# First expert's rows turned block by block, with search steps, ties and low parts in another order

### Which function is being tuned?

```python
def _attn_ref(r, k, v, w, u):                       # state: 48 x 48 for each batch and head
    for t in range(S):
        cur = np.einsum('bhd,bhe->bhde', u[None] * kt, vt)
        y[:, :, t] = np.einsum('bhd,bhde->bhe', rt, state + cur)
        state = w[None, :, :, None] * state + np.einsum('bhd,bhe->bhde', kt, vt)

def _moe_ref(x, domain_probs, w1, w2):              # N, D, E, F = 3072, 384, 4, 1024
    p = domain_probs / (domain_probs.sum(-1, keepdims=True) + 1e-09)
    for e in range(E):
        h = np.maximum(x @ w1[e], 0.0)
        out += p[:, e:e + 1] * (h @ w2[e])

def _moe2_ref(x, w_gate, w1, w2):                   # N, D, E, F = 3072, 384, 8, 1024
    cap = N // E
    logits = x @ w_gate
    order = np.argsort(-logits.flatten())
    for idx in order:                               # best pair first
        tok, e = (int(idx) // E, int(idx) % E)
        if assigned[tok] >= 0 or counts[e] >= cap:
            continue
        assigned[tok] = e
        counts[e] += 1
    for e in range(E):
        mask = assigned == e
        h = np.maximum(x[mask] @ w1[e], 0.0)
        out[mask] = h @ w2[e]

def reference(**kwargs):                            # r, k, v: 4 x 8 x 768 x 48
    x = attention; x = _moe_ref(x, ...); return _moe2_ref(x, ...)
```

### What does the change do?

The first expert's rows get a semaphore for each block of 128, and the nine transposes go block by block. Their high parts are written by ScalarE as before; their low parts are made by VectorE from PSUM (`first_rows`), without ScalarE's second copy and GpSimd's subtraction. Two more search pieces of the second list stand ahead of these transposes, and the steps behind them stand at other parts of the products. In the second round the ties, ranks, numbers and search steps of the third list stand at earlier parts. VectorE's third round (`third_round`) has each low part one place ahead of the old order; the first stands ahead of `place`. Places in the third expert's round move by a part or two.

```diff
@@
 r_e = sem("r_e")
 g_in = sem("g_in")
+g_one = [sem(f"g_one{b}") for b in range(QB)]
 g_t = sem("g_t")
 g_full = sem("g_full")
 g_lo = sem("g_lo")
@@
         weights(0, f)
     eng.wait_ge(x2_out, OUT2)
     for c in range(KC):
-        rows(0, c)
+        eng.wait_ge(g_t, c + 1)
+        eng.activation(xs_hi[:, c, 0:CAP], ps[:, (6, 4, 5)[c], 0:CAP], ACT.Copy).then_inc(g_full, 1)
     slot(0)
     with eng.Fori(1, E2 - 1) as s:
         slot(s)
@@
         then_dma(*ticks, (r_idx, s + 1), *([] if isinstance(s, int) and s == 0 else [(g_t, s * KC)]))
         for b in range(QB):
             eng.indirect_dma_start(out=xg[:, b, :], out_offset=None, in_=x2_rows,
-                                   in_offset=bass.IndirectOffsetOnAxis(ap=idx[:, s, b:b + 1], axis=0)).then_inc(g_in, 16)
+                                   in_offset=bass.IndirectOffsetOnAxis(ap=idx[:, s, b:b + 1], axis=0)).then_inc(g_one[b] if s == 0 else g_in, 16)
     def rows(s, c):
         eng.wait_ge(g_full, s * KC + (c + 1))
@@
     weights(0, 0)
     gather(0, [(x2_out, OUT2)])
-    weights(0, 1)
-    for c in range(KC):
-        rows(0, c)
-    for f in range(2, LOOK):
+    for f in range(1, LOOK):
         weights(0, f)
     for s in range(E2):
         slot(s)
@@
         eng.scalar_tensor_tensor(out=h_lo[:, f % SLOTS, 0:CAP], in0=ps[:, 4 + f % SLOTS, 0:CAP], scalar=0.0,
                                  in1=h_hi[:, f % SLOTS, 0:CAP].bitcast(fp32), op0=ALU.max, op1=ALU.subtract).then_inc(m_lo, 1)
+    def first_rows(c):
+
+        eng.wait_ge(g_full, c + 1)
+        eng.tensor_tensor(xs_lo[:, c, 0:CAP], ps[:, (6, 4, 5)[c], 0:CAP], xs_hi[:, c, 0:CAP].bitcast(fp32), ALU.subtract).then_inc(g_lo, 1)
+
     def prefer():
         step(eng.tensor_reduce(raw, keys[:], AX.X, ALU.max))
@@
             split_keys(total)
         eng.wait_ge(v_ch, done[0])
         step(eng.tensor_copy(taken_p, taken[:]))
+
+    def third_round():
+
+        low_part(1, 0)
+        place(2)
+        spots(0, 2)
+        low_part(1, 1)
+        spots(2, KC)
+        low_part(1, 2)
+        find(3, 0)
+        low_part(1, 3)
+        judge(3, 0)
+        number(2)
+        find(3, 1)
+        low_part(1, 4)
+        judge(3, 1)
+        find(3, 2)
+        judge(3, 2)
+        find(3, 3)
+        low_part(1, 5)
+        judge(3, 3)
+        find(3, 4)
+        judge(3, 4)
+        find(3, 5)
+        low_part(1, 6)
+        judge(3, 5)
+        close(3)
+        low_part(1, 7)
+        again()
+        settle(3)
+        remove()
     def around(s):
@@
         judge(s + 1, 4)
         find(s + 1, 5)
         low_part(s - 1, 5)
-        if s == 2:
+        judge(s + 1, 5)
+        if s == 3:
             low_part(s - 1, 6)
-        judge(s + 1, 5)
         close(s + 1)
-        low_part(s - 1, 7 if s == 2 else 6)
+        low_part(s - 1, 7 if s == 3 else 6)
     step(eng.tensor_scalar(keys[:], keys[:], 0.0, None, ALU.add))
     prefer()
@@
         find(1, t)
         judge(1, t)
     find(1, 4)
-    low_part(0, 0)
+    for c in range(KC):
+        first_rows(c)
     judge(1, 4)
     find(1, 5)
-    low_part(0, 1)
+    low_part(0, 0)
     judge(1, 5)
     close(1)
+    low_part(0, 1)
+    again()
     low_part(0, 2)
-    again()
     settle(1)
-    low_part(0, 3)
     remove()
     place(1)
     spots(0, 2)
-    low_part(0, 4)
+    low_part(0, 3)
     spots(2, KC)
     find(2, 0)
-    low_part(0, 5)
+    low_part(0, 4)
     judge(2, 0)
     number(1)
     find(2, 1)
     judge(2, 1)
+    low_part(0, 5)
     find(2, 2)
-    low_part(0, 6)
     judge(2, 2)
     find(2, 3)
+    low_part(0, 6)
+    judge(2, 3)
+    find(2, 4)
     low_part(0, 7)
-    judge(2, 3)
-    for t in range(4, STEPS):
-        find(2, t)
-        judge(2, t)
+    judge(2, 4)
+    find(2, 5)
+    judge(2, 5)
     close(2)
     again()
     settle(2)
     remove()
-    for s in range(2, E2 - 3):
+    third_round()
+    for s in range(3, E2 - 3):
         around(s)
         again()
         settle(s + 1)
-        if s > 2:
+        if s > 3:
             low_part(s - 1, 7)
         remove()
@@
     def gathered(s, c):
         if c == 0:
-            eng.wait_ge(g_in, s * (16 * QB) + 16 * QB)
+            eng.wait_ge(g_in, s * (16 * QB))
         eng.wait_ge(m_lo, s * FT + (c + 1))
         bank = (6, 4, 5)[c]
         for b in range(QB):
@@
             eng.wait_ge(m_lo, s * FT + (f + (2 if f < 2 else 1)))
         if f == 0:
             eng.wait_ge(g_full, s * KC + max(c + 1, 2))
-            eng.wait_ge(g_lo, s * KC + (c + 1))
+            eng.wait_ge(g_lo, s * KC + max(c + 1, 2))
         m = three(ps[:, 4 + f % SLOTS, 0:CAP], w_hi[:, f, c * P:(c + 1) * P], w_lo[:, f, c * P:(c + 1) * P],
                   xs_hi[:, c, 0:CAP], xs_lo[:, c, 0:CAP], c == 0, c == KC - 1)
         if c == KC - 1:
@@
     late_down(47, 58)
     numbers(0)
     late_down(58, TD * FT)
-    for t in range(3):
+    for t in range(4):
         counts(1, t)
         narrowed(1, t)
-    for c in range(KC):
-        gathered(0, c)
-
-    products(0, 0, 2)
-    counts(1, 3)
-    products(0, 2, 3)
-    narrowed(1, 3)
-    products(0, 3, 5)
+    for b in range(QB):
+        eng.wait_ge(g_one[b], 16)
+        for c in range(KC):
+            t = eng.transpose(ps[:, (6, 4, 5)[c], b * P:(b + 1) * P], xg[:, b, c * P:(c + 1) * P], ident)
+            if b == QB - 1:
+                t.then_inc(g_t, 1)
+
     counts(1, 4)
-    products(0, 5, 6)
+    products(0, 0, 1)
     narrowed(1, 4)
-    products(0, 6, 8)
+    products(0, 1, 3)
     counts(1, 5)
-    products(0, 8, 9)
+    products(0, 3, 4)
     narrowed(1, 5)
-    products(0, 9, 13)
+    products(0, 4, 7)
     ties(1)
-    products(0, 13, 18)
+    products(0, 7, 13)
     ranks(1)
-    products(0, 18, 28)
+    products(0, 13, 24)
     numbers(1)
-    products(0, 28, 30)
+    products(0, 24, 26)
     counts(2, 0)
+    products(0, 26, 27)
+    narrowed(2, 0)
+    products(0, 27, 30)
+    counts(2, 1)
     products(0, 30, 31)
-    narrowed(2, 0)
+    narrowed(2, 1)
     products(0, 31, 33)
-    counts(2, 1)
+    counts(2, 2)
     products(0, 33, 34)
-    narrowed(2, 1)
-    products(0, 34, 36)
-    counts(2, 2)
-    products(0, 36, 37)
     narrowed(2, 2)
+    products(0, 34, 37)
+    counts(2, 3)
     products(0, 37, TURNED)
+    narrowed(2, 3)
     gathered(1, 0)
     gathered(1, 1)
-    products(0, TURNED, TURNED + 1)
-    counts(2, 3)
-    products(0, TURNED + 1, TURNED + 2)
-    narrowed(2, 3)
-    products(0, TURNED + 2, TURNED + 3)
+    products(0, TURNED, TURNED + 2)
+    counts(2, 4)
+    products(0, TURNED + 2, TURNED + KC)
+    narrowed(2, 4)
     gathered(1, 2)
-    products(0, TURNED + 3, TURNED + 4)
-    counts(2, 4)
-    products(0, TURNED + 4, TURNED + 5)
-    narrowed(2, 4)
-    products(0, TURNED + 5, TURNED + 7)
+    products(0, TURNED + KC, TURNED + KC + 2)
     counts(2, 5)
-    products(0, TURNED + 7, TURNED + 8)
+    products(0, TURNED + KC + 2, TURNED + KC + 3)
     narrowed(2, 5)
-    products(0, TURNED + 8, TURNED + 9)
+    products(0, TURNED + KC + 3, 2 * FT * KC)
     STEADY = [(3, 1), (3, 1), (2, 1), (4, 1), (2, 1), (3, 1)]
@@
         ranks(s + 1)
         products(s - 1, TURNED + KC + 1, 2 * FT * KC)
-    products(1, 0, 2)
     ties(2)
-    products(1, 2, 8)
+    products(1, 0, 5)
     ranks(2)
-    products(1, 8, 18)
+    products(1, 5, 15)
     numbers(2)
-    at_part = 18
-    for t in range(STEPS - 1):
-        in_count, in_flags = STEADY[t]
-        products(1, at_part, at_part + in_count)
-        counts(3, t)
-        products(1, at_part + in_count, at_part + in_count + in_flags)
-        narrowed(3, t)
-        at_part += in_count + in_flags
+    at_part = steps(2, 15)
     products(1, at_part, TURNED)
     gathered(2, 0)
     gathered(2, 1)
-    products(1, TURNED, TURNED + 1)
-    counts(3, STEPS - 1)
-    products(1, TURNED + 1, TURNED + 2)
-    narrowed(3, STEPS - 1)
-    products(1, TURNED + 2, TURNED + KC)
+    products(1, TURNED, TURNED + KC)
+    ties(3)
     gathered(2, 2)
-    products(1, TURNED + KC, TURNED + KC + 2)
-    ties(3)
-    products(1, TURNED + KC + 2, 2 * FT * KC)
-
-    products(2, 0, 2)
+    products(1, TURNED + KC, 2 * FT * KC)
+
     ranks(3)
-    products(2, 2, 13)
+    products(2, 0, 11)
     numbers(3)
-    at_part = steps(3, 13)
-    products(2, at_part, TURNED)
+    at_part = steps(3, 11)
+    products(2, at_part, TURNED - 1)
+    ties(4)
+    products(2, TURNED - 1, TURNED)
     gathered(3, 0)
     gathered(3, 1)
-    ties(4)
     products(2, TURNED, TURNED + KC)
     gathered(3, 2)
-    products(2, TURNED + KC, TURNED + KC + 3)
+    products(2, TURNED + KC, TURNED + KC + 1)
     ranks(4)
-    products(2, TURNED + KC + 3, 2 * FT * KC)
+    products(2, TURNED + KC + 1, 2 * FT * KC)
     with eng.Fori(4, E2 - 2) as s:
         around(s)
```

### What did one profiled run look like?

The page is one execution under the profiler, slowest core; times in us unless marked ns, Lnnn a source line. Parts: engine busy times, 40 slices in busy tenths (PEclk is TensorE's granted clock), DMA queues, the critical chain, the costliest instruction groups (busy, mean ns, idle before and its releaser), DMA issues.

```text
span 1243.3 us, 22835 instructions
## 1 busy us (share of the span) xinstructions
PE 1180.0 (95%) x8662; PEld 1057.5 (85%) x8662; DVE 601.5 (48%) x1612; ACT 305.3 (25%) x669; POOL 362.3 (29%) x286
## 2 busy tenths in 40 slices
PE   4778999999999999999999999999997989999997
PEld 3666999999899999999999999998786877888997
DVE  8998221222322222224444278787564656665511
ACT  5776111111111111111111111112102223333552
POOL 6676300004300000700000530000005545566884
PEclk9999999999999999999999999999997989999999
DMA  7776100001100000300000000000022333343531
GB/s 270 256 275 234 51 0 0 0 0 51 51 0 0 0 0 0 107 7 13 13 0 13 25 27 26 25 26 26 1 87 86 122 119 117 103 134 99 168 102 38
DMA packets 29714, 83.01 MB, mean 67 GB/s; under 512 B 3936, under 2 KB 8416, under 8 KB 29664
## 3 DMA queue, kind: packets, MB, share of 16 engines
q1 hardware_dynamic: 26592, 72.89, 17.4%
q0 software_dynamic: 3072, 9.44, 2.3%
HBM read 72.88 MB, written 9.44 MB: 66 GB/s over the span
## 4 chain that ended last, share of the span: by engine, by line
PE 82%; DVE 10%; issue 3%; POOL 2%; ACT 1%; DMA 0%; DVEq 0%; ACTq 0%; POOLq 0%
PE ps L1187 26%; PE ps L1189 25%; PE ps L1188 25%; PE ps L1308 2%; POOL w_lo L566 1%; DVE att L696 1%; DVE ks L663 1%; DVE onehot L914 1%; ACT att L368 1%; DVE st L678 1%; DVE own L686 1%; DVE xs L704 1%; PE ps L1322 1%; PE ps L1255 1%; DVE rs L668 1%
## 5 line engine op out<-in xcount | busy, mean ns | idle before, releaser
L1187 PE MATMUL ps<-w_hi,h_hi 128*128 128x384 f32 x904 | 311.1, 344 | 6.6 <-DVE h_lo L880 4.9
L747 DVE SCALAR_TENSOR_TENSOR h_lo<-ps,h_hi 128x512 fp32r<-128x512 f32 x176 | 121.5, 691 | 403.5 <-ACT h_hi L429 403.1
L1189 PE MATMUL ps<-w_hi,h_lo 128*128 128x384 f32 x904 | 305.2, 338 | 0.0
L1188 PE MATMUL ps<-w_lo,h_hi 128*128 128x384 f32 x904 | 304.5, 337 | 0.0
L1187 PE MATMUL ps<-xs,w_hi 128*128 (+2 forms) x768 | 295.1, 384 | 1.1 <-POOL xs L577 1.1
L1189 PE MATMUL ps<-xs,w_lo 128*128 (+2 forms) x768 | 293.0, 381 | 0.0
L1188 PE MATMUL ps<-xs,w_hi 128*128 (+2 forms) x768 | 292.8, 381 | 0.0
L429 ACT ACTIVATE h_hi<-ps 128x512 fp32r<-128x512 f32 x176 | 105.6, 600 | 626.2 <-PE ps L1189 626.2
L499 POOL TENSOR_TENSOR w_hi<-w_raw,zero_t 128x768 fp32r<-128x768 f32 x28 | 41.2, 1470 | 510.3 <-PE ps L1189 510.3
L566 POOL TENSOR_TENSOR w_lo<-w_raw,w_hi 128x768 fp32r<-128x768 f32 x64 | 116.1, 1835 | 246.4 <-ACT w_hi L449 246.1
L1187 PEld LDWEIGHTS ps<-w_hi,h_hi 128*128 128x128 f32 x904 | 170.5, 189 | 14.4 <-DVE h_lo L880 6.0
(11 more groups left out here) (176 smaller groups left out, 1065.5 us busy)
## 6 DMA issues: line engine op xcount, KB each, us to landing
w_raw<-experts SPq DMA_DIRECT2D x96, 384.0 KB, 3.3
rkv<-rkv_tok SPq DMA_DIRECT2D x24, 576.0 KB, 4.6
rk<-rk_t SPq DMA_DIRECT2D x24, 512.0 KB, 3.6
x_rows<-x_tok SPq DMA_DIRECT2D x4, 768.0 KB, 3.5
gate_two<-w_gate_rows SPq DMA_DIRECT2D x4, 384.0 KB, 3.1
w_raw<-w_gate_rows SPq DMA_DIRECT2D x8, 192.0 KB, 2.3
x_rows<-x_tok SPq DMA_DIRECT2D x8, 192.0 KB, 2.2
xg<-x_rows,idx POOLq DMA_INDIRECT x24
```

Of the source, the lines that this page charges most:

```text
L747: eng.scalar_tensor_tensor(out=h_lo[:, f % SLOTS, :], in0=ps[:, 4 + f % SLOTS, :], scalar=0.0, in1=h_hi[:, f % SLOTS, :].bitcast(fp32), op ...
L1187: eng.matmul(out, a_hi, b_hi_, start=first, stop=False)
L1188: eng.matmul(out, a_hi, b_lo_, start=False, stop=False)
L1189: return eng.matmul(out, a_lo, b_hi_, start=False, stop=last)
```

### What were the times without the change?

| | before |
|---|---|
| median of 3 runs | 1244.2 us (1240.7 to 1251.41) |
| profiled execution: time, span | 1245.09 us, 1243.3 us |
| granted TensorE clock, mean | 0.987 |
| TensorE matmuls busy | 1180.0 us, 95% |
| VectorE, ScalarE, GpSimd busy | 601.5, 305.3, 362.3 us |
| chain that ended last: TensorE, VectorE | 82%, 10% |

### What did the forecast say?

TensorE was taken to bound the kernel, at 95% of the span. The first gather, third round and third list were summed as 2 + 5 + 2.5 = 9.5 us of gain, giving 1234.7 us, with 1227 to 1244 us.

### Did it help?

New time over old: 0.9878, so faster.

The kernel takes 1231.51 us (median of 4 runs, 1230.11 to 1235.27); the kernel before, timed beside it, takes 1247.81 us (4 runs, 1240.7 to 1255.07). The ratio is 0.9878, with a 95% interval of 0.9835 to 0.992: 1.2% faster. The two profiled executions have spans of 1229.9 and 1243.3 us, 13.4 us apart, and mean granted clocks of 0.992 and 0.987.

A forecast was written before the change was run, and what follows sets the result against it.

The forecast's parts named there:

- First gather: First round, TensorE's 2.95 us wait for the first expert's rows: filled by the fourth search step's counts and flags, 2 us.
- the low clock behind: Stretch behind the first gather, at a granted clock of 0.67: not counted on to change.
- turning by block gains little: First gather's transposes: search pieces ahead keep them back until the blocks are nearly all there, so little gain by itself.
- Third round: TensorE's 4.44 us wait for the second expert's first low part: 2.5 to 3.5 us idle, perhaps 2 us clock; together 5.
- third list: Steps three products sooner end the 1.67 us wait before the third turning: 1.5 us, perhaps 1 us more one round later.
- the second low part then waits about 1 us for the placing: VectorE's third round: with the first low part put ahead, the second waits for the placing instead, about 1 us.
- The feared side: Numbers and ties, now earlier in the products, wait for VectorE and drop the clock; two such stretches would give 1250 us.

### Why was the prediction right in range and direction, and its gain too small?

The forecast was 1234.7 us, 9.5 us under the 1244.2 us known then, with 1227 to 1244 us; the measured median is 1231.51 us, 1.2% under the kernel before where 0.8% was forecast. A gain of over 1% had been given a chance of 0.26, one within 1% a chance of 0.69; the interval of the ratio reaches from 0.8% to 1.65%.

The main cause of the outcome: TensorE, which bounds the kernel, waited less for VectorE, and ran less at the low clock behind such waits. Between 936 and 1080 us its waits fell from 16.3 to 8.5 us, and of the 13.4 us between the two profiled spans 9.4 us lie in the second expert's round, 4.9 us of them idle time and 4.5 us clock. Runs that took the change apart bear out that both halves count: with the first gather, the second search and the third list's ties and ranks alone the kernel took 1239.03 us, 8.7 us less than before; with everything but those it took 1241.32 us, 6.4 us less. Both had the new places in the third expert's round.

- First gather, forecast at 2 us for filling its wait with the fourth search step: the first round became 2.8 us shorter, but the number is luck in the main. At equal work (six search steps, ties and 13 parts done) the new gather had won 0.9 us; the counts that fill the wait of 2.95 us wait 1.31 us themselves, and the low clock behind, which the forecast left as it was, lasted until about 960 us and not 957.5 us. The other 2.0 us came from a place that the forecast didn't name: later in the round the wait for the numbers of the second list fell from 1.32 to 0.36 us, and the low clock behind it (0.62 over 4.5 us) went with it. That turning by block gains little was forecast too, and is shown: when TensorE awaited all three blocks first, 3.81 us passed from the matmul on the fourth step's flags to the first product, and 3.82 us with the change as it is.
- Third round, forecast at 5 us for the first low part's 4.44 us wait, and third list, at 1.5 us for the last low part's 1.67 us wait plus 1 us a round later. Rounds 2 and 3 gave 9.4 + 1.1 = 10.5 us where 7.5 us were forecast. The waits named were the ones that went. The undersized term is the low clock. The forecast counted 2 us of it behind the first wait and nothing behind the second; the two stretches cost 2.8 and 1.7 us.
- That the second low part then waits about 1 us for the placing was not so in the changed kernel, where the idle there is 1.33 us for the spots (`spots`, VectorE's marks that the numbers are made from). With VectorE's new order alone the waits were 0.88 us for the first and 0.62 us for the second low part, so this step fitted that order by itself and missed that the earlier search steps give VectorE a lead. With the old order put back into the changed kernel the first wait was 2.85 us and not 4.44: the lead is 1.6 us.
- The steps of the third list, credited with the 1.67 us before the third turning (the transposes of the last third of the next expert's columns): with them at their old parts the wait returned at 1.67 us, with low clock behind it, and the round was 2.7 us longer. But the 1.33 us wait for the spots went in exchange, so only 0.5 us of this are idle time; the rest is clock, and another execution with the new places lost 2.8 us by the clock behind the 1.33 us (40.8 us for the round). A gain of 1.5 us from these places alone is not shown.
- The feared side, new waits on VectorE that drop the clock, was real: 1.33 us for the spots in the second round and 1.31 us for the ranks in the third are new. In the profiled execution of the changed kernel both rounds ran at full clock; in one of a kernel with the same second round the clock did fall behind the 1.33 us, for 2.8 us. That the profiled execution was spared this is luck.

The terms of the sum were treated as if each had its own wait. They do not: VectorE's new order took 4.5 us off the second round when put alone into the kernel before, and 1.7 us on top of the rest of the change.

### What carries over to other kernels?

Where a busy engine waits on a slower helper at a few points, put what the bound engine needs next ahead of the helper's long work, and move the helper's inputs forward in the bound engine's order. Measure the two together, since both shorten the same wait, and look at what wait comes in exchange: here 1.33 us for 1.67 us. Price a wait of the bound engine with the clock that may fall behind it: here 4.44 us of idle cost 2.8 us more, 1.67 us cost 1.7 us more, and 1.32 us cost 1.7 us more. Check a gain at a point of equal work before crediting it to one step: of 2.8 us in the first round 0.9 us belonged to the step that was credited. Splitting a transfer's wait gained nothing here (3.81 against 3.82 us), since the search step that TensorE does first ended after the last piece had landed and the transposes followed it without idle.

### What did the runs show of the hardware that was not expected?

Whether the clock falls behind a wait differs between executions of the same order. Behind the same 1.33 us wait in the second round one execution stayed at full clock (38.0 us for the round) and another, of a kernel whose second round is the same, fell to 1.2 GHz for a while (40.8 us). Behind a wait of 2.85 us one stayed at 1.00, another fell to 0.50 right behind it. The length of the wait alone doesn't tell: behind the 1.67 us before the third turning the clock fell in all four executions that had it, while behind the wait of 1.28 to 1.31 us for the ranks in the third round it stayed at 1.00 in all six.

The spread of whole runs goes with the clock: 22 runs of the kernel before took 1241.48 us (mean clock 0.990) to 1255.85 us (0.974), while four of the changed one took 1230.11 to 1235.27 us at 0.987 to 0.992. The steadiness comes with the first half of the change: four kernels that have it (new first gather, second search, third list's ties and ranks) spread over 4.1 to 6.3 us (4 to 10 runs each), and three that don't, the kernel before among them, over 11.6 to 14.4 us (10 to 22 runs). So the gain by medians (16.3 us) is larger than that of the two profiled executions (13.4 us): the kernel before was profiled at a clock of 0.987, above the median of its 22 runs (0.978). Where the clock was low in the slower of those runs is open.

The Trainium skill, "TensorE: Matmul & The Clock Gate", section "What's actually happening", says that the same kernel shows 6, 11 or 14 matmuls at the low clock at its start from run to run. The runs here show such a difference in the middle of the kernel and behind a wait, with 38.0 and 40.8 us for the round, which that sentence does not speak of.
